# Gathered expert rows turned by VectorE in 32x32 squares, in place of TensorE

## The diff under test

A row of the table is stored as four pieces of 128 numbers, each with four copies of the logits' difference behind it. For all blocks but the first three, GpSimd gathers each block by four indirect DMAs: partition group a (32 partitions) of piece column b gets piece a of the rows 32b to 32b + 31. VectorE's transpose of 32x32 squares then gives the turned block in PSUM, with the inputs of a row spread over the partitions in another order; the rows of `w1` are loaded in that order (`load_spread`). The first three blocks are gathered as whole rows, put in that order by a VectorE copy (`order_rows`) and turned by TensorE as before. The piece numbers are spread over the partition groups by sixteen small matmuls (`spread_names`) and one VectorE step.

```diff
-ROW = DM + 16
+QUAD = 4
+PIECE_W = P + 4
+ROW = QUAD * PIECE_W
...
+def spread_part(w1, e, k, a):
+
+    rows = w1[e][P * a + P // QUAD * 2 * k:P * a + P // QUAD * (2 * k + 2), :]
+    return rows.rearrange("(c i) f -> i c f", i=P // QUAD)
...
-                sp.dma_start(ybuf[bass.ds(i * TT, TT), 0:DM].rearrange("(b p) d -> p b d", p=P), y_sb[:]
-                             ).then_inc(y_stored, 16)
+                for b in range(TB):
+                    rows = ybuf[bass.ds(i * TT + b * P, P), :].rearrange("p (a w) -> p a w", a=QUAD)
+                    sp.dma_start(rows[:, :, 0:P], y_sb[:, b, :].rearrange("p (a w) -> p a w", a=QUAD)
+                                 ).then_inc(y_stored, 16)
...
+            def load_spread(e, k, at_part, signal):
+
+                for a in range(QUAD):
+                    src = spread_part(w1, e, k, a)
+                    dst = raw[P // QUAD * a:P // QUAD * (a + 1), at_part * QW:(at_part + 1) * QW]
+                    sp.dma_start(dst.rearrange("p (c f) -> p c f", c=src.shape[1]), src).then_inc(signal, 16)
...
# TensorE
-            def unit_x(u, piece, blocks=None):
-                for j in blocks or gathered(piece):
-                    pe.wait_ge(u_in[j % UB_A], 16 * buffer_uses(u, j))
+            def first_unit_x(blocks):
+
+                for j in blocks:
+                    pe.wait_ge(u_ordered, j + 1)
                     for d in range(DC):
-                        x = nc.tensor.transpose(psX[j % UB_A][:, d, 0:R], u_row[0:R, j % UB_A, d * P:(d + 1) * P], ident[0:R, 0:R])
+                        x = nc.tensor.transpose(psX[j][:, d, 0:R], y_sb[0:R, j, d * P:(d + 1) * P], ident[0:R, 0:R])
                     x.then_inc(u_tx, 1)
+
+            def spread_names():
+
+                pe.wait_ge(named, 1)
+                for b in range(QUAD):
+                    for a in range(QUAD):
+                        part = slice(P // QUAD * a, P // QUAD * (a + 1))
+                        x = nc.tensor.matmul(psIdx[part, b // 2, b % 2, :], ident[:, P // QUAD * b:P // QUAD * (b + 1)],
+                                             name_sb, start=True, stop=True, skip_group_check=True)
+                x.then_inc(spread, 1)
...
             def unit(u, e):
                 unit_first(u, 0, e)
-                unit_x(u, 1)
                 unit_second(u, 0, e)
                 unit_first(u, 1, e)
-                if e < E - 1:
-                    unit_x(u + 1, 0)
                 unit_second(u, 1, e)
-                if e == E - 1:
-                    unit_x(u + 1, 0)
...
# VectorE
+            def order_rows(j):
+
+                dve.wait_ge(u_in[j], 16)
+                nc.vector.tensor_copy(y_sb[:, j, :].rearrange("p (c a i) -> p a c i", c=DC, a=QUAD),
+                                      u_row[:, j, :, 0:P].rearrange("p a (c i) -> p a c i", c=DC)).then_inc(u_ordered, 1)
+
+            def unit_turn(u, j):
+
+                b = j % UB_A
+                dve.wait_ge(u_in[b], 16 * QUAD * buffer_uses(u, j) - 16 * (QUAD - 1))
+                nc.vector.transpose(psX[b].rearrange("p c (b r) -> p b c r", b=QUAD),
+                                    u_row[:, b, :, 0:P].rearrange("p b (c i) -> p b c i", c=DC)
+                                    ).then_inc(u_turned, 1)
...
             def unit_low_h(u, piece, sent):
                 for f in range(FC2):
...
+                    if piece == 0 and f in (4, 6):
+                        unit_turn(u, UB_A + (f - 4) // 2)
+                    if piece == 1 and f in (3, 5, 7):
+                        unit_turn(u + 1, (f - 3) // 2)
...
             low_x(4)
             part(QUANTA + 2)
             finish(2)
+            piece_rows()
             low_h(3)
             part(QUANTA + 3)
+            for j in gathered(0):
+                order_rows(j)
...
# GpSimd
+            def unit_pieces(j, idx, c):
+
+                for b in range(QUAD):
+                    pool.sem_inc(dma_turn, 1)
+                    nc.gpsimd.indirect_dma_start(u_row[:, j % UB_A, b, :], None, ypieces,
+                                                 bass.IndirectOffsetOnAxis(idx[:, b, c:c + 1], 0),
+                                                 bounds_check=most_pieces, oob_is_err=False).then_inc(u_in[j % UB_A], 16)
...
             def unit(u):
-                steps = 6 * u + 1
+                steps = 3 * u + 2
                 at_col, next_col = unit_col(pool, u), unit_col(pool, u + 1)
-                pool.wait_ge(u_read, UB * u + UB_A)
-                unit_x(u, 1, at_col, steps + 1)
                 nc.gpsimd.tensor_copy(idx_out[:], sidx[:, bass.ds(at_col, UB)]).then_inc(u_ix, 1)
-                pool.wait_ge(u_ix, steps + 2)
+                pool.wait_ge(u_ix, steps + 1)
                 for j in gathered(0):
                     unit_sums(u, j)
                 pool.wait_ge(u_read, UB * u + UB)
-                unit_x(u + 1, 0, next_col, steps + 3)
-                for j in summed(0):
...
+                unit_indices(0, next_col, steps + 2)
+                for j in gathered(0):
+                    unit_pieces(j, idx_ua, j)
+                    if j > 0:
+                        pool.wait_ge(u_sent, 16 * UB * u + 16 * j)
+                        unit_sums(u, j - 1 + UB_A)
+                    if j in summed(0):
+                        unit_scatter(u, j)
+                pool.wait_ge(u_read, UB * u + UB + UB_A)
+                unit_indices(1, next_col, steps + 3)
+                unit_pieces(UB_A, idx_ub, 0)
+                unit_scatter(u, UB_A - 1)
+                unit_pieces(UB_A + 1, idx_ub, 1)
+                unit_scatter(u, UB_A)
+                unit_scatter(u, UB_A + 1)
```

More of the change, by code:

```diff
@@ L67 @@
 WE = DC * F2 + FC2 * DM
+STORED = 16 * TB
 PLACE_BITS = WE.bit_length() - 1
@@ L104, in constants @@
         "half_pi": np.full((P, 1), np.pi / 2),
+        "group": (np.arange(P) // (P // QUAD))[:, None],
         "one": np.ones((P, E)),
@@ L124, in build @@
         small = sb("small", [P, at["one"][1] - c0])
-        sm = {n: small[:, at[n][0] - c0:at[n][1] - c0] for n in ("iota", "token", "half_pi", "one")}
+        sm = {n: small[:, at[n][0] - c0:at[n][1] - c0] for n in ("iota", "token", "half_pi", "group", "one")}
         bfc = sb("bfc", [P, 2 * P], BF16)
@@ L220, in program @@
         ps = c.enter_context(nc.psum_tensor("ps", [P, 8, 512], F32))
+        UCOL = TCOL - SLOTC
         psH = ps[:, 0:2, :]
@@ L264, in program @@
         u_div = sb("u_div", [P, UB_A])
-        idx_ua = sb("idx_ua", [P, UB_A], I32)
-        idx_ub = sb("idx_ub", [P, UB - UB_A], I32)
+        idx_ua = sb("idx_ua", [P, QUAD, UB_A], I32)
+        idx_ub = sb("idx_ub", [P, QUAD, UB - UB_A], I32)
         idx_out = sb("idx_out", [P, UB], I32)
-        idx_last = sb("idx_last", [P, UB_A], I32)
+        piece_idx = sb("piece_idx", [P, QUAD, UCOL], I32)
         early_f = sb("early_f", [P, 4 * EARLY + 1])
@@ L283, in program @@
         tab = y_flat[:, -4 * TCOL:].rearrange("p (r c) -> p r c", r=4)
+        name_sb = tab[:, 2, 0:UCOL]
         row = angle[0:1, 0:7 * NG].rearrange("p (r g) -> p r g", g=NG)
@@ L370, in program @@
         u_wstep = sem("u_wstep"); u_done = sem("u_done"); u_sent = sem("u_sent"); u_ix = sem("u_ix")
+        u_turned = sem("u_turned"); named = sem("named"); spread = sem("spread"); pieces_known = sem("pieces_known")
         uraw_in = [sem(f"uraw_in{i}") for i in range(2)]
@@ L452, in y_of_act, with raw_loads, uraw_loads @@
             return 2 if isinstance(i, int) and i == LAST else 1
+        def raw_loads(k, uses):
+            return 16 * min(uses, 1) + (16 * (QUAD if k < 2 else 1) if uses == 2 else 0)
+        def uraw_loads(e, k):
+            return 16 * (QUAD + 1) * (e - 1) + 16 * (QUAD if k < 2 else QUAD + 1)
         def half_of(k, half):
@@ L461, in _ @@
         def _(sp):
-            sp.sem_inc(y_stored, 16)
-            sp.sem_inc(d_stored, 16)
+            sp.sem_inc(y_stored, STORED)
+            sp.sem_inc(d_stored, STORED)
             def load_v(b, g):
@@ L555, in store_y @@
                 sp.wait_ge(y_act, i + 1 + more if more else i + 1)
-                sp.dma_start(ybuf[bass.ds(i * TT, TT), 0:DM].rearrange("(b p) d -> p b d", p=P), y_sb[:]
-                             ).then_inc(y_stored, 16)
+                for b in range(TB):
+                    rows = ybuf[bass.ds(i * TT + b * P, P), :].rearrange("p (a w) -> p a w", a=QUAD)
+                    sp.dma_start(rows[:, :, 0:P], y_sb[:, b, :].rearrange("p (a w) -> p a w", a=QUAD)
+                                 ).then_inc(y_stored, 16)
             def store_diff(i):
                 sp.wait_ge(diff_done, i + 1)
-                sp.dma_start(ybuf[bass.ds(i * TT, TT), DM:ROW].rearrange("(b p) d -> p b d", p=P), diff[:]
-                             ).then_inc(d_stored, 16)
+                for b in range(TB):
+                    rows = ybuf[bass.ds(i * TT + b * P, P), :].rearrange("p (a w) -> p a w", a=QUAD)
```

(95 more changed lines are left out.)

23 lines of the change are left out of this document (11 added, 12 removed).

## The program it belongs to

```python
logits = x @ w_gate
noisy = logits + np.log1p(np.exp(x @ w_noise)) * noise
top2 = np.argpartition(-noisy, 2, axis=1)[:, :2]
w = softmax_of_the_two(np.take_along_axis(noisy, top2, axis=1))
out = np.zeros((2304, 512))
for e in range(8):                      # w1[e] is 512 x 1024, w2[e] is 1024 x 512
    for k in range(2):
        mask = top2[:, k] == e
        h = np.maximum(x[mask] @ w1[e], 0.0)
        out[mask] += w[mask, k, None] * (h @ w2[e])
```

## Baseline

| | |
|---|---|
| timed | 1011.49 us, median of 3 (1010.3 to 1012.42) |
| profiled execution, first to last instruction (the one time that was kept of it) | 1007.8 us |
| PE busy | 992.0 us (98%) |
| DVE, ACT, POOL busy | 575.2, 445.8, 354.9 us (57%, 44%, 35%) |
| granted TensorE clock | 1.000 |
| PE in 720 to 1008 us, of 288 us | 283.76 us busy |
| DVE and POOL in the same stretch | 113.06 and 93.65 us busy |

### One profiled run, no edit

The page is one execution under the profiler, slowest core; times in us unless marked ns, Lnnn a source line. Parts: engine busy times, 40 slices in busy tenths (PEclk is TensorE's granted clock), DMA queues, the critical chain, the costliest instruction groups (busy, mean ns, idle before and its releaser), DMA issues. The chain is left out here.

```text
span 1007.8 us, 17738 instructions
## 1 busy us (share of the span) xinstructions
PE 992.0 (98%) x6176; PEld 877.2 (87%) x6176; DVE 575.2 (57%) x1189; ACT 445.8 (44%) x1091; POOL 354.9 (35%) x349
## 2 busy tenths in 40 slices
PE   7999999999999999999999999999999999999998
PEld 5878898888889889889888888999898989999896
DVE  4888766576576576576676754434344444424322
ACT  5989665453454544534547333333132323323111
POOL 2656786222222222222231355143241425133241
PEclk9999999999999999999999999999999999999999
DMA  9787356000000000005006154434353533434130
GB/s 203 178 177 170 74 138 227 33 2 1 31 1 31 0 1 31 1 0 186 14 12 231 55 187 137 144 108 143 130 176 113 177 130 109 142 125 154 41 110 30
DMA packets 101252, 99.60 MB, mean 99 GB/s; under 512 B 72707, under 2 KB 73187, under 8 KB 101184
## 3 DMA queue, kind: packets, MB, share of 16 engines
q1 hardware_dynamic: 86352, 66.38, 22.2%
q0 software_dynamic: 10000, 31.15, 10.0%
q10 hardware_dynamic: 4832, 1.18, 0.7%
HBM read 80.61 MB, written 20.07 MB: 100 GB/s over the span
## 5 line engine op out<-in xcount | busy, mean ns | idle before, releaser
L1807 POOL TENSOR_TENSOR g_lo<-gate,g_hi 128x384 fp32r<-128x384 f32 x95 | 98.0, 1031 | 278.3 <-ACT g_hi L1099 278.3
L1159 ACT ACTIVATE uh_hi<-ps 128x306 fp32r<-128x306 f32 (+1 forms) x112 | 47.8, 426 | 274.1 <-PE ps L155 270.3
L154 PE MATMUL ps<-ux_lo,w_hi 128*128 128x306 f32 (+1 forms) x448 | 136.5, 305 | 0.0
L155 PE MATMUL ps<-ux_hi,w_hi 128*128 128x306 f32 (+1 forms) x448 | 136.0, 304 | 0.0
L153 PE MATMUL ps<-ux_hi,w_lo 128*128 128x306 f32 (+1 forms) x448 | 135.8, 303 | 0.1
L153 PE MATMUL ps<-x_hi,w_lo 128*128 128x384 f32 x384 | 133.6, 348 | 0.1
L1543 DVE SCALAR_TENSOR_TENSOR uh_lo<-ps,uh_hi 128x306 fp32r<-128x306 f32 (+1 forms) x112 | 53.3, 476 | 136.3 <-ACT uh_hi L1159 127.8
L155 PE MATMUL ps<-x_hi,w_hi 128*128 128x384 f32 x384 | 129.3, 337 | 0.0
L154 PE MATMUL ps<-x_lo,w_hi 128*128 128x384 f32 x384 | 129.2, 337 | 0.0
L153 PE MATMUL ps<-w_hi,g_lo 128*128 128x512 f32 x288 | 114.0, 396 | 0.5 <-DVE g_lo L1504 0.5
L155 PE MATMUL ps<-w_hi,g_hi 128*128 128x512 f32 x288 | 114.0, 396 | 0.0
(11 more groups left out here) (230 smaller groups left out, 2033.3 us busy)
## 6 DMA issues: line engine op xcount, KB each, us to landing
xT<-in_w SPq DMA_DIRECT2D x32, 1024.0 KB, 9.2
out<-table SPq DMA_DIRECT2D x18, 256.0 KB, 3.9
y_rows<-y_sb SPq DMA_DIRECT2D x6, 768.0 KB, 3.5
y_sb<-in_w_out SPq DMA_DIRECT2D x16, 256.0 KB, 3.4
q_raw<-in_q SPq DMA_DIRECT2D x40, 96.0 KB, 3.2
k_raw<-in_k SPq DMA_DIRECT2D x30, 96.0 KB, 2.8
w_raw<-in_w_in SPq DMA_DIRECT2D x4, 512.0 KB, 5.0
v_near<-in_v SPq DMA_DIRECT2D x8, 256.0 KB, 3.7
```

Source lines behind the costliest of these rows:

```text
L154: nc.tensor.matmul(psum, s_hi, m_lo, start=False, stop=False)
L155: return nc.tensor.matmul(psum, s_hi, m_hi, start=False, stop=stop)
L1159: nc.scalar.activation(u_h[0][:, f, piece_at[piece]], psH[:, f % 2, 0:PIECE[piece]], ACT.Relu).then_inc(u_hhi, 1)
L1807: nc.gpsimd.tensor_tensor(g2[1][:, f % 2, :], gate[:, f % 2, :], g2[0][:, f % 2, :], ALU.subtract).then_inc(glo_done, 1)
```

## On the chip

Run time went up by 0.51%.

The changed kernel takes 1016.36 us (median of 9 runs, 1012.91 to 1019.51) against 1011.49 us (9 runs): a ratio of 1.0051, 95% interval 1.0034 to 1.0068. It is slower, above the forecast range. The profiled execution, one of these runs, has a span of 1015.8 us, 8.0 us more than before.

What follows compares the result with a forecast made beforehand. TensorE was taken to bound the kernel in the experts' stage; 13.3 - 3 - 2 - 1 = 7.3 us saved from 1011.5 gave 1004 us, with 8 in 10 between 999 and 1012.

Steps and rivals of the forecast that it cites:

- TensorE's turns saved: Units of experts 1 to 7: eight turns (0.83 us) go in seven units, twelve (1.25 us) in six, removing 13.3 us.
- VectorE's reordering of the first three blocks: Before the first unit: VectorE reorders three blocks ahead of splits that TensorE needs, giving back 3 us.
- spreading the row names: Sixteen small matmuls that spread the row names cost 1 to 3 us, entered in the sum as 2 us.
- late gathers in the first unit: In the first unit, gathers that come late cost about 1 us.
- the turns on VectorE are hidden: In each unit, VectorE's five turns of 512 columns were expected free up to about 1.2 us, its idle time per step.
- The rival: In units: four-fold gathers stretch, turns wait some 3 us, TensorE stands still seven times, about 1019 us; slower overall: 0.14.

## Review

### Why the prediction was wrong

It forecast 1004 us: 13.3 us of TensorE's turns saved, 6 us given back at the entry to experts 1 to 7 (3 for VectorE's reordering of the first three blocks, 2 for spreading the row names, 1 for late gathers in the first unit). The kernel took 1016.36 us, 0.51% more than before.

**The main cause is the entry to the units, and it is two faults of the change of about 4 us each.** Experts 1 to 7 are worked in one unit each. The first unit's first split of the hidden rows (`uh_lo`) started at 606.21 us before and at 619.71 us in the changed kernel, 13.5 us later, where the forecast allowed 5; that is 8.5 of the 15.3 us by which the profiled span missed the forecast (8.0 us longer instead of 7.3 shorter). Each fault was undone, alone and with the other, and timed against the kernel before (where the reordering moves back, TensorE's first twelve turns move too; where the loads are whole, the rows of w1 lie in the old order, so that experts 1 to 7 multiply other pairs of numbers in the same amount of work):

| w1 loads | VectorE's reordering of the first three blocks | ratio to the kernel before, 95% interval |
|---|---|---|
| four DMAs of 32 partitions | ahead of expert 0's last splits (the change) | 1.0051 (1.0034 to 1.0068) |
| four DMAs of 32 partitions | behind them | 1.0012 (0.9998 to 1.0026) |
| one DMA of 128 partitions | ahead of them | 1.0006 (0.9986 to 1.0026) |
| one DMA of 128 partitions | behind them | 0.9972 (0.9954 to 0.9990) |

Within the noise the effects add: 0.39% and 0.45% alone, 0.79% together, some 8 us, which is more than the 5 us by which the change lost.

**The term that was missing: the narrow loads.** The sum had no term for loading w1 in four pieces of 32 partitions. Packets of 4 KB took a median of 159 ns in the whole loads and about 300 ns in the narrow ones; with the DMA engines full, one window of 5 us moved 254 GB/s with narrow and 383 GB/s with whole loads. The rows and the sums of expert 0, fetched beside them, land late. Put alone into the kernel before, the narrow loads cost 0.30% (0.17 to 0.42; the numbers multiplied are other pairs there too): VectorE idled 4.7 us for the sums (2.2 before), and TensorE waited 2.7 us for the rows, a wait that the kernel before does not have. The Trainium skill, page "SBUF — State Buffer", section "Door 1: The DMA port swizzle (why [64,N] ≈ [32,N])", states that a range of 32 partitions reaches 8 of the 16 ports and so has half the bandwidth of 128. The trace agrees in size, 300 against 159 ns a packet; it does not show the ports.

**The term that was too small: the reordering.** The forecast saw that three gathers are awaited by VectorE ahead of the low part of x, and gave it 3 us. With the reordering moved back alone, the kernel took 0.39% or some 4 us less; in the profiled executions the stretch from VectorE's first step of the plan (the count of the units) to that first split went from 55.1 to 49.0 us, 6 us. Two steps failed. The first is the landing time: the forecast took the gathers at the times that the kernel before showed, the last issued at 593.25 us; in the changed kernel it was issued at 602.50 us. It stands in GpSimd's queue behind a scatter and a fetch of sums, and the scatter waits for a VectorE step that idled 5.3 us for sums landing beside the narrow loads; with whole loads alone that idle time was 2.6 us and the gather was issued at 595.12 us. The second is the path: the forecast measured the slack up to the split of the hidden rows (`h_lo`), as what TensorE needs next. TensorE waited 5.4 us for the split ahead of it, the low part of x (`xe_lo`), and 0.2 us for `h_lo`. With whole loads alone it still waited 3.4 us for `xe_lo`.

**What idling costs twice.** Behind TensorE's waits of 2.2, 5.4 and 3.2 us the granted clock fell from 2.4 to 1.2 GHz for a time: a mean of 0.69 in 555 to 560 us, 0.58 and 0.73 in 605 to 615, 0.66 in 670 to 675, and 1.000 throughout before. That is about 5.5 us of work lost besides the waits, which the sum had no term for. Not every wait is followed by it: with the reordering moved back alone, a wait of 2.9 us at 663 us left the clock at 1.00, while one of 1.9 us at 555 us was followed by a mean of 0.66.

**What was right: the turns on VectorE are hidden.** 35 turns took 0.72 us each, and the splits around them still waited for ScalarE alone. In the steady units the change gave 1.5 us each; the forecast took 0.83 + 1.25 = 2.1. Half of the difference is seen in the trace as TensorE's waits of 0.3 us a unit; the other half is not explained. The waits come so: the last of three turns waits for its rows, then 4.5 us of weight splits stand in VectorE's queue, and only then the sum of block 2, for whose PSUM bank TensorE waits. In unit 0 the same order cost a wait of 3.2 us and the clock behind it, as its gathers began late: those of its own blocks 3 and 4 were issued from 621.39 us, behind its first split, those of unit 1 from 664.12 us, ahead of that unit's. The forecast gave the first unit's late gathers 1 us; unit 0 took 60.3 us, 4.7 more than the 55.6 of a steady unit. VectorE's timeline there:

```profile
661.07 0.73 DVE L1602 STREAM_TRANSPOSE ps<-u_row 128x512 f32<-128x512 f32 x1 [4.28 <-DMA u_row<-y_rows,idx_ua]
...
664.92 4.49 DVE L1648 TENSOR_TENSOR w_lo<-xT,w_hi 128x2048 fp32r<-128x2048 f32 x2 [1.03 <-ACT w_hi L1223]
669.33 0.75 DVE L1638 SCALAR_TENSOR_TENSOR x_row<-ps,u_w,x_row 122x512 f32<-122x512 f32 x1
```

This reading was not tried by a run of its own: no kernel ran with block 2's sum ahead of the weight splits.

**The rival.** The strongest way to a loss was told as four times as many gathers stretching to 1.74 us each, for about 1019 us. The time came near by luck, the reason did not hold: the gathers stayed at a mean of 1.18 to 1.24 us (a median of 1.0), and the steady units became faster. Only in unit 0 did TensorE stand for some 3 us behind a turn that waited for rows, once and not seven times. The matmuls that spread the row names, put at 2 us, took 1.1 (583.95 to 585.04 us).

**What stays open.** With both faults undone the kernel gains 0.28%, not the 7 us of the forecast. The stretches of its profiled execution (1008.87 us, 1.6 us above its median) show where the rest is, as differences to the kernel before:

| stretch | forecast, us | the change | both faults undone |
|---|---|---|---|
| start to the first split of unit 0 | +5 | +13.5 | +5.1 |
| unit 0 | -1.1 | +2.9 | +2.2 |
| units 1 to 5 | -10.4 | -7.5 | -7.1 |
| unit 6 to the end | -0.8 | -0.8 | -0.8 |

With both undone the entry costs what was forecast. What is still missing lies in the units: 3.3 us in unit 0, where TensorE waits 2.5 us for the sum of block 2 and the clock falls behind it, and 3.3 us in units 1 to 5 together. No run tried to win these back. Nor were the stores of the rows in pieces of 512 bytes tried alone: with them the window of 540 to 545 us moved 164 GB/s (162 with whole loads of w1) instead of 405, with the DMA engines full.

### What to carry to other kernels

When a transformation moves off the bottleneck engine, cost the layout that it needs as well: here the turn was hidden, and the weights' loads in the layout for it cost 0.3 to 0.45%. Look for what a new wait stands in front of in its engine's own order, in the transition into the stage as much as in the steady state. Here loads of the same bytes (w1 of one expert, in the units) took some 7 us over 128 partitions, 11 in pieces of 32 partitions, and 28 over 128 with a source whose outermost dimension was 4, so the bytes alone do not give the time of a load.

### What the runs showed of the hardware

- A VectorE turn of 32x32 squares, 128x512 in fp32 from SBUF into PSUM, took 0.72 us.
- Loads into 32 partitions took about 300 ns for a 4 KB packet, those into 128 partitions 159 ns. Two loads of 128 partitions whose source has an outermost dimension of 4 kept 161 ns a packet, had mostly four packets in flight instead of sixteen, left the DMA share at 0.43 in a window, and made the kernel 2.7% slower.
- GpSimd issued an indirect gather on 128 partitions in 1.0 us where nothing held it, whether it brought 2112 bytes a partition or 528 (shortest 1.00 and 0.99 us), so the four gathers of a block in pieces cost four times the issue.
- The granted clock of TensorE fell to 1.2 GHz behind waits of 1.9 to 5.4 us, but stayed at 2.4 GHz behind others of 1.6 to 2.9 us.
